# Moving the first weight loads, the end of attention and the Fourier work of two batches in a fused attention and perceptron kernel

**Trace summary.** How to read it: one execution, slowest core, us unless ns; L and a number is a source line. 1 busy time by engine, 2 the same in 40 slices (tenths; PEclk the granted TensorE clock), 3 DMA queues, 4 the chain that set the end, 5 groups by cost and what they waited for, 6 DMA issues and landing times.

```text
span 1014.5 us, 14727 instructions
## 1 busy us (share of the span) xinstructions
PE 999.5 (99%) x5676; PEld 889.5 (88%) x5677; DVE 426.9 (42%) x1212; ACT 304.4 (30%) x724; POOL 69.1 (7%) x96
## 2 busy tenths in 40 slices
PE   9999999999999999999999999999999999999998
PEld 6776878999999999999999889899999999999997
DVE  5886553222223523264737836444223522222221
ACT  6887433112212412121422512213112411111110
POOL 0000000000000000122403303311000000000000
PEclk9998589999999999999999999999999999999999
DMA  9950011221033432403435522431332422202200
GB/s 255 276 147 11 11 55 51 78 78 72 7 120 105 136 125 94 128 13 125 141 105 170 194 89 79 156 110 63 110 135 59 160 94 94 94 1 94 94 32 31
DMA packets 67223, 101.15 MB, mean 100 GB/s; under 512 B 27186, under 2 KB 34834, under 8 KB 67155
## 3 DMA queue, kind: packets, MB, share of 16 engines
q1 hardware_dynamic: 63666, 90.46, 27.7%
q0 software_dynamic: 3200, 9.45, 3.1%
q10 hardware_dynamic: 288, 0.31, 0.1%
HBM read 67.17 MB, written 33.03 MB: 99 GB/s over the span
## 4 chain that ended last, share of the span: by engine, by line
PE 92%; DVE 3%; issue 2%; ACT 1%; DMA 1%; POOL 1%; SPq 0%; DVEq 0%; ACTq 0%; POOLq 0%
PE pair_bank L1163 13%; PE pair_bank L1165 13%; PE pair_bank L1164 13%; PE bank L1186 12%; PE bank L1187 12%; PE bank L1185 12%; PE bank L1058 3%; PE pair_bank L1036 3%; PE bank L1232 2%; PE bank L1046 2%; PE bank L1249 1%; PE bank L1084 1%; PE bank L1260 1%; PE bank L1068 1%; PE bank L1201 1%
## 5 line engine op out<-in xcount | busy, mean ns | idle before, releaser
L795 DVE SCALAR_TENSOR_TENSOR hl<-pair_bank,hh 128x384 fp32r<-128x384 f32 x192 | 106.9, 557 | 519.2 <-ACT hh L542 519.2
L542 ACT ACTIVATE hh<-pair_bank 128x384 fp32r<-128x384 f32 x192 | 94.3, 491 | 625.1 <-PE pair_bank L1165 625.1
L1163 PE MATMUL pair_bank<-uh,w1h 128*128 128x384 f32 x768 | 260.4, 339 | 1.7 <-DVE ul L790 1.7
L1165 PE MATMUL pair_bank<-uh,w1l 128*128 128x384 f32 x768 | 259.1, 337 | 0.0
L1164 PE MATMUL pair_bank<-ul,w1h 128*128 128x384 f32 x768 | 258.2, 336 | 0.0
L1185 PE MATMUL bank<-w2h,hh 128*128 128x512 f32 x576 | 226.7, 394 | 0.9 <-DVE hl L795 0.9
L1187 PE MATMUL bank<-w2h,hl 128*128 128x512 f32 x576 | 227.5, 395 | 0.0
L1186 PE MATMUL bank<-w2l,hh 128*128 128x512 f32 x576 | 227.1, 394 | 0.0
L1163 PEld LDWEIGHTS pair_bank<-uh,w1h 128*128 128x128 f32 x768 | 144.4, 188 | 10.0 <-DVE ul L790 2.1
L1164 PEld LDWEIGHTS pair_bank<-ul,w1h 128*128 128x128 f32 x768 | 144.4, 188 | 7.0
L1165 PEld LDWEIGHTS pair_bank<-uh,w1l 128*128 128x128 f32 x768 | 144.2, 188 | 0.0
(11 more groups left out here) (106 smaller groups left out, 813.9 us busy)
## 6 DMA issues: line engine op xcount, KB each, us to landing
wraw<-w SPq DMA_DIRECT2D x64, 256.0 KB, 3.6
half<-res SPq DMA_DIRECT2D x36, 256.0 KB, 2.1
res<-half SPq DMA_DIRECT2D x12, 768.0 KB, 5.7
u_in<-un_t SPq DMA_DIRECT2D x12, 768.0 KB, 4.7
u_t<-acts SPq DMA_DIRECT2D x4, 1152.0 KB, 5.0
u_in<-u_t SPq DMA_DIRECT2D x6, 768.0 KB, 6.2
mixed<-res SPq DMA_DIRECT2D x18, 256.0 KB, 2.1
x<-mixed POOLq DMA_DIRECT2D x24, 192.0 KB, 5.5
```

The source lines that it names most:

```text
L542: nc.scalar.activation(hh[:, s % 2, :], hid_bank[s % 2][:, 0:GT], ACT.Relu).then_inc(s_hh, 1)
L795: nc.vector.scalar_tensor_tensor(hl[:, s % 2, :], hid_bank[s % 2][:, 0:GT], 0.0, hh[:, s % 2, :].bitcast(f32), ALU.max, ALU.subtract).then ...
L1163: mm(dst, w1h[:, f, c, :], uh[i][:, c, :], start=(c == 0), stop=False)
L1165: ins = mm(dst, w1l[:, f, c, :], uh[i][:, c, :], start=False, stop=(c == CT - 1))
```

**Timings so far.**

| | before |
|---|---|
| median of 3 runs | 1014.84 us (1014.39 to 1017.05) |
| the profiled execution's own time | 1016.31 us |
| its span in the profile | 1014.5 us |
| TensorE busy | 999.5 us (99%) |
| VectorE busy | 426.9 us (42%) |
| ScalarE busy | 304.4 us (30%) |
| mean granted TensorE clock | 0.981 |
| granted clock in the 40 slices, in tenths | 9998589999999999999999999999999999999999 |

**Task.**

```python
# q, k, v: (4, 8, 576, 64); heads 0-3 use a local mask of 32 keys, heads 4-7 a strided one
attn = softmax(where(mask, q @ k.T / 8, -1e9))
x = (attn @ v) as (4, 576, 512)
# first block
u = x + (x.T @ U @ V).T                       # rank 32
x = u + relu(u @ w_ch1) @ w_ch2               # 512 -> 2048 -> 512
# second block
u = x + real(fft(fft(x, axis=1), axis=2))
un = (u - mean(u)) / sqrt(var(u) + 1e-6)
out = u + relu(un @ w_ch1) @ w_ch2
```

**Modification.** The diff does these things. SyncE issues the loads of the first four weight pieces before the inputs of batch three (index 2) instead of after those of batch four. At the end of attention, VectorE's last mix_split moves from ahead of the perceptron steps to behind relu_low(0), and the last four spread and add_u operations start one step later; of the eight hidden chunks of the first two steps, one more falls behind the last gather. Two PSUM banks swap roles between out_bank and side_bank, and turn() waits for the last sums of attention only at its third tile. The Fourier work of batches three and four begins two steps later, and dft_step(s), which stores the normalised tiles, now stands ahead of the loads of the next group's u and residual on SyncE.

```diff
--- before.py
+++ after.py
@@ -52,7 +52,7 @@
 STEPS = GROUPS_ALL * FP
 PASS_STEPS = NG * FP
 PP = 2 * FP
-BEGIN = [PASS_STEPS + at for at in (18, 31, 44, 57)]
+BEGIN = [PASS_STEPS + at for at in (18, 31, 46, 59)]
 SIDE = 17
 
 
@@ -200,7 +200,7 @@
         bank = [pair_bank[:, i, :] for i in range(2)]
         bank += [ctx.enter_context(nc.psum_tensor(f"bank{i}", [P, 512], f32)) for i in range(2, 8)]
         g_bank, xt_bank, o_bank, h_bank, pt_bank = bank[3:]
-        hid_bank, out_bank, side_bank = (bank[0], bank[1]), (bank[2], bank[3], bank[7]), (bank[4], bank[5], bank[6])
+        hid_bank, out_bank, side_bank = (bank[0], bank[1]), (bank[2], bank[5], bank[7]), (bank[4], bank[3], bank[6])
 
         def sem(name):
             return ctx.enter_context(nc.semaphore(name))
@@ -375,10 +375,13 @@
             for g in range(3):
                 sp.dma_start(v3raw[RANK * g:RANK * g + RANK, :], v_mix).then_inc(s_const2, 16)
             for b in range(1, BATCH):
+                if b == 2:
+                    for i in range(RING):
+                        load_piece(i)
                 for h in range(2):
                     load_qk(b, h)
                     load_v(b, h)
-            for i in range(PP):
+            for i in range(RING, PP):
                 load_piece(i)
 
             for s in range(STEPS + 1):
@@ -388,13 +391,13 @@
                     store(group - 1)
                 if f == 0 and 1 <= group <= BATCH:
                     keep_u1(group - 1)
+                if s == PASS_STEPS + 1:
+                    load_tables()
+                dft_step(s)
                 if f == 2 and NG <= group + 1 < GROUPS_ALL:
                     load_u(group + 1)
                 if f == 3 and NG <= group + 1 < GROUPS_ALL:
                     load_res(group + 1)
-                if s == PASS_STEPS + 1:
-                    load_tables()
-                dft_step(s)
             for i in range(2):
                 sp.wait_ge(s_store[i], stored(GROUPS_ALL - 2 + i))
 
@@ -984,7 +987,6 @@
             for n in range(5):
                 dve_step(n, BATCH, False, True)
             take_parts(BATCH - 1, 1)
-            mix_split(BATCH - 1, 1)
             weight_low(2)
 
             for s in range(STEPS):
@@ -996,8 +998,10 @@
                 if group == 0:
                     for i in range(3 + 2 * f, min(5 + 2 * f, PP)):
                         weight_low(i)
-                    if f < CT:
-                        add_u(BATCH - 1, CT + f)
+                    if f == 0:
+                        mix_split(BATCH - 1, 1)
+                    if 1 <= f <= CT:
+                        add_u(BATCH - 1, CT + f - 1)
                 elif s + FP >= PASS_STEPS:
                     q, j = (s + FP) // PASS_STEPS, (s + FP) % PASS_STEPS
                     for i in pieces_at(j) if q < PASSES else ():
@@ -1193,8 +1197,7 @@
                 pe.wait_ge(s_u, CH * (batches_of(group)[1] + 1))
                 if n >= 3:
                     pe.wait_ge(s_turned, n - 2)
-                else:
-                    pe.wait_ge(s_mix, 2 * BATCH)
+                elif n == 2:
                     pe.wait_ge(s_u, CH * BATCH)
                 c0 = GT * group + P * t
                 for c in range(CT):
@@ -1274,8 +1277,8 @@
 
             def before_output(s):
                 group, f = s // FP, s % FP
-                if s < CT:
-                    spread(BATCH - 1, CT + s)
+                if 1 <= s <= CT:
+                    spread(BATCH - 1, CT + s - 1)
                 if group < NG and 3 <= f < 3 + TILES:
                     turn(TILES * group + f - 3)
                 for b in range(BATCH):
@@ -1307,10 +1310,11 @@
             early = [(0, c) for c in range(CT)] + [(1, c) for c in range(CT)]
             for n in range(5):
                 pe_step(n, BATCH, False, True)
-                for s, c in early[n and 2 * n - 1:2 * n + 1]:
+                for s, c in early[(0, 1, 2, 3, 5)[n]:(1, 2, 3, 5, 7)[n]]:
                     hidden_chunk(s, c)
             pe.wait_ge(s_xt_sb, NQ * BATCH)
             gather(BATCH - 1, 1)
+            hidden_chunk(*early[-1])
             for s in range(STEPS):
                 if 1 < s + 1 < STEPS:
                     hidden(s + 1)
```

**Outcome.** New time over old: 0.9914, so faster.

| | before | after |
|---|---|---|
| median of 19 runs each | 1014.77 us (1009.9 to 1020.5) | 1007.89 us (1001.05 to 1010.9) |
| ratio of the runs | | 0.9914, 95% interval 0.9899 to 0.9929 |
| span of the profiled execution | 1014.5 us | 1009.1 us |
| granted clock, mean of a run | 0.980 to 0.992 (mean 0.986 of 21) | 0.979 to 0.993 (mean 0.985 of 19) |

A forecast was written before the change was run, and what follows sets the result against it. TensorE was taken as the bound, short of clock in attention; 12 and about 3 us from the clock, 1.5 us at attention's end and 0.5 to 1 us from Fourier work sum to about 17 us: 998 us, range 994 to 1011 us.

The forecast's parts named there:

- The loads: Batch four of attention: loading four weight pieces ahead of batch three's inputs removes TensorE's 2.3 us wait for xn_str.
- the 12 and 3 us: Clock gains if the 2.3 us wait lowered it: 12 us in batch four, about 3 more between 124 and 132 us.
- the likeliest case: Whole kernel: the forecast of 998 us, with all gains coming, about 17 us in sum.
- The clock: Batch four of attention: if the 2.3 us wait lowered the clock to 0.50, its going saves 12 of 15.7 us lost.
- the 31 us: Batch four without the clock's fall: near 27 us plus two weight splits of 0.69 us and four smaller splits.
- The end of attention: First low half goes ahead of the mix split: of 0.9 us on hl and about 1 us on mix, 1.5 us go.
- The Fourier work: Batches three and four started later: most of 2.5 us waits for eo go, less an output eviction, 0.5 to 1 us net.
- That danger: Last two passes' start: batch four's normalised tiles, stored just before reload, come late; with the clock falling too, 1018 us.
- The branch that came: A likelier miss than the 1018 us one: the clock still falls but nothing comes late, about 1010 us.
- some 4 us of other gains: Gains apart from the clock's, at the end of attention and in the Fourier work: some 4 us.

**Why the prediction's range held and its reason did not.**

The main cause of the measured 8.7 us (7.2 to 10.2 by the interval) is that waits of TensorE behind and at the end of attention went: 3.6 us by starting batch three's Fourier work two steps later, 1.6 us by the new order on SyncE (the normalised tiles stored ahead of the next group's loads), and 2.6 us by the rearranged end of attention, 7.8 us together by the traces. With only the Fourier start put back the stretch from the first output matmul to the end grew from 863.7 to 867.3 us and the time to 1012.13 us, and the waits of 1.7 us for eo and 1.4 us for ul came back; with only the end of attention put back the waits of 1.0, 0.9 and 0.7 us for mix, hl and acts came back, and the time was 1009.53 us.

- **The loads.** The prediction said that VectorE's 1.81 us wait came from a weight load that queued too late, and that the early loads would take it away and TensorE's 2.3 us wait with it. This is the step that failed. The load had been issued at 64.1 us and lay ready some 22 us ahead of its use; the wait was for ScalarE, which had exponents and a copy ahead of the rounding in its list. After the change both waits were as long as before (1.81 and 2.3 us), and with the loads put back alone the kernel took 1008.27 us against 1007.89 us. So the 12 and 3 us that hung on it, of the 17 us forecast, did not come, and the likeliest case was 10 us too low.
- **The clock.** The prediction said that TensorE's wait is what lowers the clock in batch four, where 15.7 us are lost. The first half was right, only nothing in the change removed the wait. With VectorE's splits one attention step behind ScalarE's rounding the wait went, the granted clock stayed at 1.00 and the kernel took 989.07 us, 18.8 us below the changed kernel; with dummy matmuls in the waiting time and the lists of VectorE and ScalarE untouched the clock stayed at 1.00 too, and it took 1001.03 us. The second half was incomplete: with the dummy matmuls batch four still took 40.0 us from last scores to last scores, at a clock of 1.00 throughout, for VectorE waited for ScalarE at each of six splits, 11.1 us in all, and the dummies were busy for 8.1 us; it took 28.0 us, against the 31 us that the prediction allowed, only when these waits went with the later splits. The sum counted the wait at one of the six. Of the clock's return the traces show this: before, it rose from 0.50 at about 133 us, just behind the first dense perceptron matmuls at 131.8 us, though TensorE had been shown busy 4.74 to 5.00 of every 5 us from 95 us on; after, it rose for some 7 us from 107 us on with no dense matmul there, fell again behind the 2.0 us wait for xn_loc, and with the first dense matmuls at 131.2 us came back only at about 141 us. The Trainium skill, "TensorE: Matmul & The Clock Gate", Part 1, says that the slow level is the default and activity releases it. The traces agree in part: the clock came back for good with dense matmuls under way, but once ten us behind the first of them, and for a while without any.
- **The end of attention.** Forecast 1.5 us, measured about 2.6 us: 1.7 us ahead of the first output matmul and 0.9 us behind it. The mechanism was right; what was left out is the 0.9 us, which came in the third step as the wait of turn for the last sums of attention (0.7 us) went.
- **The Fourier work.** Forecast 0.5 to 1 us net, measured 5.3 us. Two things were mis-sized. The wait of 1.7 us for ul was not counted, though it has the same cause: VectorE's list was full from batch three's folds falling into the next pass's weight splits, both slowed by GpSimd. And the cost feared, an output eviction in the same step, was not paid: VectorE was as full as ever around it (9.60 of the 10 us from 574 to 584 us, 9.53 us before), but no wait of TensorE was left. The later start of batch four gave nothing that could be seen; its 1.3 us came with the new order on SyncE, which the prediction took only as a danger: that order alone, in the kernel before, shortened the steps concerned by 1.6 us, though the time (1014.83 us against 1015.49 us) can't resolve it, and another step took 0.5 us more in that execution. That danger, normalised tiles landing late for the last two passes, did not show either: steps 125 to the end take the same time before and after.
- **The branch that came.** The prediction had named it: the clock still falling, nothing late, about 1010 us. The range of 994 to 1011 us reached just far enough for it, and so it held; that the time came 3 us below its edge was luck, since the branch counted some 4 us of other gains and they came to 7.8 us by the traces, most of it from the Fourier work, forecast at 0.5 to 1 us. It should have been the likeliest case, and the first load's issue at 64.1 us, 28 us ahead of its use, would have made it so.

**What to carry to other kernels.**

When an engine waits for another's result, look at what that other engine was doing, and when its own input had landed, before blaming the transfer: two engines that split one piece of work in the same pipeline step make the second wait for the whole list of the first, and putting the second half one step later gave 18.8 us here, with no new wait of TensorE above 0.4 us. A short wait of TensorE can be worth more than its length if the clock falls at it: in the kernel before it fell to 0.50 at a 2.3 us wait and stayed there for some 37 us. But keeping the clock up with dummy matmuls gave 6.9 us of the 18.8 us, so the waits between the other engines have to go too. In a ledger of a small change, cut the span at a point where the rest is deterministic: the 863.7 and 869.9 us stretches told more than medians that scatter by 1%.

**What the runs showed of the hardware.**

In all six profiled executions with the 2.3 us wait TensorE's clock fell from 1.00 to 0.50 at it, between 92.8 and 95.7 us, in a stretch of short matmuls; in the two without it (later splits, and dummy matmuls, where waits of up to 1.1 us were left) it stayed at 1.00. It came back for good between 130.4 and 141.3 us, before the change at 133.0 us, some 37 us after its fall; in four of the six it also rose for some 7 us from 107 us on. In the perceptrons, waits of 1.7 us each that ended at 579 and 584 us left it at 1.00. The mean clock of equal runs ranged from 0.979 to 0.993, and runs of the changed kernel at 0.991 took about 1001 us where those at 0.981 took about 1008 us.

VectorE's subtraction of two SBUF tensors took 0.68 us alone and 1.60 to 1.77 us while GpSimd ran a tensor_tensor, while the addition of an output, which reads PSUM and SBUF, did not stretch: in the kernel after, three of them took 1.88 us from 579.09 us on, inside two GpSimd tensor_tensors that ran from 578.85 to 581.39 us, and 1.88 us before without one. The Trainium skill, "GPSIMD Engine Reference", section 1, names contention with VectorE instructions that have two SBUF inputs. These traces agree, with a factor of about 2.5.
